# Attention scores from whole q and k in alternating row halves of the array, and products of zeros on TensorE

## What was changed

Scores of all heads are made from whole q and k, one product a unit; units 0, 2 and 4 use rows 0 to 63 of the array, units 1 and 3 rows 64 to 127, in turns, with the units of each half in a bank of their own. The splitting of q and k on ScalarE, VectorE and GpSimd goes, and with it six buffers; there are four buffers of q and k where there were three, and all heads load both copies of q and k. TensorE multiplies zeros eight times before the first scores, and three times at the end of steps 0 to 9. v comes padded in one transfer instead of two, and the loads of v and of the shares and the order of some transfers move. `w_sums` has a place of its own.

```diff
 PCOL = [sum(COL1[:_u]) - sum(COL0[:_u]) for _u in range(UNITS + 1)]
-SLOTS = [(0, 1), (2, 3), (4,)]
+
+
+SLOTS = [(0, 2), (1, 3), (4,)]
+BANK_OF = {u: b for b, units in enumerate(SLOTS) for u in units}
 LOTS = [((0, 1, 2, 3), 0, BANKC), ((4,), BANKC, SEQ)]
 O_COL = [0, SPAN]
 INV_COL = SPAN + DH
...
 S2_ALONE = ALONE - 2
 VBUFS = 2
-
-RAW = 2
-QKBUFS = 3
-
-
-def attention_experts(nc, qk, va, vb, dp, w1, w2, out):
+QKBUFS = 4
+
+IDLE, IDLE_STEP = 8, 3
+
+
+def attention_experts(nc, qk, va, dp, w1, w2, out):
     ctx = ExitStack()
     with ctx:
         def sem(name):
...
         def load_qk(eng, n):
-            back = n - QKBUFS
-            if back >= RAW:
-                eng.wait_ge(q_lo_done, back + 1 - RAW)
-                eng.wait_ge(k_lo_done, back + 1 - RAW)
-            else:
-                need(eng, scores_ready[2], back + 1)
-            rows = DH if n < RAW else P
-            eng.dma_start(qk_raw[n % QKBUFS][0:rows, :], qk[n:n + 1, 0:rows, :].rearrange("a d s -> (a d) s"))\
+            need(eng, scores_ready[2], n - QKBUFS + 1)
+            eng.dma_start(qk_raw[n % QKBUFS][:, :], qk[n:n + 1, :, :].rearrange("a d s -> (a d) s"))\
                .then_inc(qk_in[n % QKBUFS], 16)
         @block.sync
         def _(sp):
             def load_v(n):
                 need(sp, o_ready[1], n - VBUFS + 1)
-                sp.dma_start(v_raw[n % VBUFS][:, 0:VCOLS - DH], va[n:n + 1, :, :]
-                             .rearrange("a p c -> (a p) c")).then_inc(v_in[n % VBUFS], 16)
-                sp.dma_start(v_raw[n % VBUFS][0:LASTQ, VCOLS - DH:VCOLS], vb[n:n + 1, :, :]
-                             .rearrange("a p c -> (a p) c")).then_inc(v_in[n % VBUFS], 16)
+                sp.dma_start(v_raw[n % VBUFS][:, :], va[n:n + 1, :, :].rearrange("a p c -> (a p) c"))\
+                  .then_inc(v_in[n % VBUFS], 16)
             def load_chunk(c):
                 s = c % STAGES
...
             for n in range(QKBUFS):
                 load_qk(sp, n)
-            sp.wait_ge(v_zeroed, VBUFS)
+            sp.dma_start(share[:, :], dp).then_inc(dp_in, 16)
             load_v(0)
+            load_v(1)
             for c in range(STAGES):
                 load_chunk(c)
-            load_qk(sp, QKBUFS)
-            load_v(1)
-            sp.dma_start(share[:, :], dp).then_inc(dp_in, 16)
             for j in range(STEPS):
                 for n in range(len(HOOKS[0])):
                     hook(j - 2, n, piece)
                 if j >= ALONE and (j - ALONE) % HEADS == 0:
                     keep_x((j - ALONE) // HEADS)
+                if j > 2 and live(j - 1):
+                    load_v(j - 1)
                 if live(j - 2):
                     store_inv(j - 2)
-                if j > 2 and live(j - 1):
-                    load_v(j - 1)
-                for c in FIRST_CHUNKS.get(j + 1, ()):
-                    if STAGES <= c and c < CHUNKS:
-                        load_chunk(c)
-                if live(j - 2):
                     load_inv(j - 2)
                 for c in FIRST_CHUNKS.get(j + 1, ()):
-                    if c >= CHUNKS:
+                    if STAGES <= c:
                         load_chunk(c)
             for j in range(STEPS, STEPS + 2):
...
             pool.affine_select(out=dist[:, :], in_=dist[:, :], compare_op=ALU.is_ge, fill=MASKED,
                                base=WINDOW - 1 - P, pattern=[[1, SPAN]], channel_multiplier=-1)\
                 .then_inc(dist_made, 1)
-
-            for i in range(VBUFS):
-                pool.memset(v_raw[i][:, VCOLS - DH:VCOLS], 0.0).then_inc(v_zeroed, 1)
             pool.memset(ident[:, :], 0.0).then_inc(ident_made, 1)
             pool.wait_ge(ident_made, 1)
             pool.affine_select(out=ident[:, :], in_=ident[:, :], compare_op=ALU.not_equal, fill=1.0,
                                base=0, pattern=[[-1, P]], channel_multiplier=1).then_inc(ident_made, 1)
-
-            def q_low(n):
-
-                need(pool, k_lo_done, n - RAW)
-                for c in FIRST_CHUNKS.get(n - 3, ()):
-                    pool.wait_ge(stage_free[c % STAGES], c // STAGES + 1)
-                pool.wait_ge(q_hi_done, n + 1 - RAW)
-                lower = q_stack[n % 2][DH:P, :]
-                pool.tensor_tensor(lower, qk_raw[n % QKBUFS][DH:P, 0:SEQ], lower.bitcast(F32),
-                                   ALU.subtract).then_inc(q_lo_done, 1)
-
-            def k_low(n):
-                pool.wait_ge(k_hi_done, n + 1 - RAW)
-                pool.wait_ge(q_lo_done, n + 1 - RAW)
-                pool.tensor_tensor(k_lo[n % 2][:, :], qk_raw[n % QKBUFS][:, SEQ:2 * SEQ],
-                                   k_hi[n % 2][:, :].bitcast(F32), ALU.subtract).then_inc(k_lo_done, 1)
             def weights_lo(c):
                 s = c % STAGES
...
                     cols = wc_cols(i, q)
                     pool.tensor_tensor(wc_lo[:, cols], src, wc_hi[:, cols].bitcast(F32), ALU.subtract).then_inc(done, 1)
-            pool.wait_ge(ident_made, 2)
             for j in range(STEPS):
-                if live(j + 2) and j + 2 >= RAW:
-                    q_low(j + 2)
-                    k_low(j + 2)
                 for c in FIRST_CHUNKS.get(j, ()):
                     weights_lo(c)
             for e in range(1, NEXP):
...
         @block.scalar
         def _(act):
-            def make_q_hi(n):
-                act.wait_ge(qk_in[n % QKBUFS], (n // QKBUFS + 1) * 16)
-                need(act, scores_ready[2], n - 1)
-                act.activation(q_stack[n % 2][:, :], qk_raw[n % QKBUFS][:, 0:SEQ], ACT.Copy).then_inc(q_hi_done, 1)
-
             def group_hi(r, k):
                 for b in range(2):
...
             def exponents(n):
                 par = n % 2
-                for u in range(UNITS):
-                    act.wait_ge(scores_read[u // 2], n + 1)
+                for u in chain(*SLOTS):
+                    act.wait_ge(scores_read[BANK_OF[u]], n + 1)
                     row = probs[par][0:ROWS[u], PCOL[u]:PCOL[u + 1]]
                     act.activation(row, row, ACT.Exp, bias=neg_max[par][0:ROWS[u], u:u + 1], scale=-1.0,
                                    accum_out=sums[par][0:ROWS[u], u:u + 1]).then_inc(exp_done[u], 1)
...
                     transposed(j - 2)
                 hook(j - 1, 1, piece)
                 hook(j - 1, 2, piece)
-                if live(j + 2) and j + 2 >= max(4, RAW):
-                    make_q_hi(j + 2)
                 if live(j):
                     exponents(j)
-                if RAW <= j + 2 < 4:
-                    make_q_hi(j + 2)
-                if live(j + 4):
-                    load_qk(act, j + 4)
+                if live(j + QKBUFS):
+                    load_qk(act, j + QKBUFS)
                 for c in FIRST_CHUNKS.get(j, ()):
                     weights_hi(c)
                 hook(j, 0, piece)
...
                 dve.scalar_tensor_tensor(ps[:, :], y_later[t % 2][:, :], share[:, own:own + 1], ps[:, :],
                                          ALU.mult, ALU.add).then_inc(acc_later[t % 2], 1)
+            dve.memset(zeros[:, :], 0.0).then_inc(idle_set, 1)
             for i in range(2):
                 dve.memset(sums[i][:, :], 1.0).then_inc(stats_set, 1)
             dve.memset(sums_eps[:, :], 0.0).then_inc(stats_set, 1)
...
                     part = share[:, e * nt:(e + 1) * nt]
                     dve.tensor_tensor(part, part, share_inv[:, :], ALU.mult).then_inc(share_step, 1)
                 dve.wait_ge(share_step, 2 * NEXP + 1)
-
-            def make_k_hi(n):
-                dve.wait_ge(qk_in[n % QKBUFS], (n // QKBUFS + 1) * 16)
-                need(dve, scores_ready[2], n - 1)
-                dve.tensor_copy(k_hi[n % 2][:, :], qk_raw[n % QKBUFS][:, SEQ:2 * SEQ]).then_inc(k_hi_done, 1)
             dve.wait_ge(dist_made, 3)
             for h in range(HEADS):
...
                     add_bias(j, 2)
                 if live(j - 2):
                     keep_inv(j - 2)
-                if live(j + 2) and j + 2 >= RAW:
-                    make_k_hi(j + 2)
                 hook(j - 1, 1, piece)
                 if live(j - 2):
                     transposed(j - 2)
...
                 hook(j - 1, 2, piece)
                 for r, k in group_tiles(j - 1):
                     group_lo(r, k)
-                if j == 2:
+                if j == 1:
                     make_shares()
                 if live(j + 1):
                     add_bias(j + 1, 0)
...
         @block.tensor
         def _(pe):
-            def scores(n, b):
-                par = n % 2
-                if n < RAW:
-                    pe.wait_ge(qk_in[n % QKBUFS], (n // QKBUFS + 1) * 16)
-                else:
-                    pe.wait_ge(q_lo_done, n + 1 - RAW)
-                    pe.wait_ge(k_lo_done, n + 1 - RAW)
-                need(pe, scores_read[b], n)
-                for i, u in enumerate(SLOTS[b]):
-                    k0 = max(u - 1, 0) * P
-                    keys = COL1[u] - COL0[u]
```

(66 more changed lines are left out.)

## The computation

```python
# q, k, v: (4, 8, 576, 64); w1: (4, 512, 1024); w2: (4, 1024, 512)
scores = q @ k.T / sqrt(64) + slope[h] * -abs(i - j)   # per batch and head
scores = where((i - j >= 0) & (i - j < 128), scores, -1e9)
scores = scores - max(scores)
attn = exp(scores) / (sum(exp(scores)) + 1e-9)
x = (attn @ v)            # heads side by side: (2304, 512)
p = domain_probs / (sum(domain_probs) + 1e-9)
out = sum(p[:, e] * (relu(x @ w1[e]) @ w2[e]) for e in range(4))
```

## Where the time went without the edit

| | |
|---|---|
| median of three runs | 917.22 us (914.86 to 917.44) |
| profiled execution, its own time | 923.48 us |
| span of the profiled execution | 921.7 us |
| TensorE busy | 894.9 us (97%) |
| VectorE busy | 521.8 us (57%) |
| ScalarE busy | 370.1 us (40%) |
| GpSimd busy | 178.4 us (19%) |
| granted TensorE clock, mean | 0.983 |

### Its profile

The page is one execution under the profiler, slowest core; times in us unless marked ns, Lnnn a source line. Parts: engine busy times, 40 slices in busy tenths (PEclk is TensorE's granted clock), DMA queues, the critical chain, the costliest instruction groups (busy, mean ns, idle before and its releaser), DMA issues.

```text
span 921.7 us, 14295 instructions
## 1 busy us (share of the span) xinstructions
PE 894.9 (97%) x5032; PEld 802.1 (87%) x5032; DVE 521.8 (57%) x1285; ACT 370.1 (40%) x998; POOL 178.4 (19%) x187
## 2 busy tenths in 40 slices
PE   6788999999999999999999999999999999999998
PEld 4667989889899898989989889899898898998996
DVE  5987787786543454743626827636368267264331
ACT  5666655555242233613506416224165153251320
POOL 4665733332031400000005220000033200000000
PEclk9878999999999999999999999999999999999999
DMA  6466545451131124132124342321242333303102
GB/s 189 154 196 214 163 133 186 128 180 51 57 109 58 53 82 140 46 115 92 58 82 136 92 152 78 115 92 45 82 137 90 115 128 94 113 1 114 58 30 74
DMA packets 58326, 97.46 MB, mean 106 GB/s; under 512 B 8816, under 2 KB 29456, under 8 KB 58256
## 3 DMA queue, kind: packets, MB, share of 16 engines
q1 hardware_dynamic: 54224, 80.03, 27.2%
q10 hardware_dynamic: 4032, 16.52, 5.7%
HBM read 72.85 MB, written 23.67 MB: 105 GB/s over the span
## 4 chain that ended last, share of the span: by engine, by line
PE 83%; DVE 5%; DMA 5%; POOL 3%; issue 2%; ACT 1%; SPq 1%; DVEq 0%; POOLq 0%
PE bank L1146 31%; PE bank L1128 19%; PE bank L1081 11%; PE bank L1090 11%; PE bank L1063 4%; PE bank L1031 3%; PE bank L1048 3%; DMA stage<-w 3%; POOL wc_lo L569 2%; DMA acc_dram<-acc 1%; PE bank L1071 1%; DVE probs L860 1%; DVE sums_eps L874 1%; ACT w_hi L600 0%; DVE acc L813 0%
## 5 line engine op out<-in xcount | busy, mean ns | idle before, releaser
L1128 PE MATMUL bank<-xc_hi,wc_hi 128*128 128x384 f32 x504 | 170.2, 338 | 2.6 <-ACT snap L633 2.4
L1128 PE MATMUL bank<-xc_hi,wc_lo 128*128 128x384 f32 x504 | 169.3, 336 | 0.0
L1146 PE MATMUL bank<-w_hi,hs_hi 128*128 128x512 f32 x432 | 168.3, 390 | 1.0 <-DVE hs_lo L805 1.0
L1128 PE MATMUL bank<-xc_lo,wc_hi 128*128 128x384 f32 x504 | 169.2, 336 | 0.0
L1146 PE MATMUL bank<-w_hi,hs_lo 128*128 128x512 f32 x432 | 168.4, 390 | 0.0
L1146 PE MATMUL bank<-w_lo,hs_hi 128*128 128x512 f32 x432 | 168.3, 390 | 0.0
L633 ACT ACTIVATE snap<-bank 128x384 f32<-128x384 f32 x108 | 52.9, 489 | 229.3 <-PE bank L1128 229.1
L813 DVE SCALAR_TENSOR_TENSOR acc<-bank,share,acc 128x512 f32<-128x512 f32 x54 | 40.4, 748 | 138.8 <-PE bank L1146 138.8
L569 POOL TENSOR_TENSOR wc_lo<-stage,wc_hi 128x256 fp32r<-128x256 f32 x36 | 28.2, 810 | 433.4 <-DVE w_sums L762 433.4
L1128 PEld LDWEIGHTS bank<-xc_hi,wc_hi 128*128 128x128 f32 x504 | 95.1, 189 | 6.0 <-ACT snap L633 3.9
L805 DVE SCALAR_TENSOR_TENSOR hs_lo<-snap,hs_hi 128x384 fp32r<-128x384 f32 x108 | 63.5, 588 | 60.4 <-ACT hs_hi L643 58.8
(11 more groups left out here) (87 smaller groups left out, 1485.2 us busy)
## 6 DMA issues: line engine op xcount, KB each, us to landing
stage<-w SPq DMA_DIRECT2D x128, 128.0 KB, 2.7
qk_raw<-qk ACTq DMA_DIRECT2D x28, 576.0 KB, 4.2
acc_dram<-acc SPq DMA_DIRECT2D x54, 256.0 KB, 2.0
acc<-acc_dram SPq DMA_DIRECT2D x54, 256.0 KB, 2.9
xs<-x_dram SPq DMA_DIRECT2D x16, 768.0 KB, 5.2
inv_bc<-inv_dram SPq DMA_DIRECT2D x32, 144.0 KB, 3.0
x_dram<-x SPq DMA_DIRECT2D x4, 1152.0 KB, 6.1
out<-acc SPq DMA_DIRECT2D x18, 256.0 KB, 2.0
```

The lines of the kernel that those rows point to most:

```text
L1128: last = pe.matmul(ps[:, 0:GROUP], wt[:, w], xt[:, at], start=first and k == 0 and m == 0, stop=k == HALF_K - 1 and m == 2, skip_group_che ...
L1146: last = pe.matmul(y_later[t % 2][:, :], ht[:, h], wt[:, f * DM:(f + 1) * DM], start=at == 0 and m == 0, stop=at == FT - 1 and m == 2)
```

## Timing with the edit

Change in run time: +1.5%.

The changed kernel took 930.75 us (median of four, 926.45 to 935.41) against 917.33 us before in the same set of runs: slower by a ratio of 1.0147, 95% interval 1.0087 to 1.0208. The forecast of 902 us, and its range to 914 us, had it on the wrong side. Both profiled executions are long ones: 935.41 us here is the slowest of the four, and the 923.48 us before are more than any other run of that kernel took (912.76 to 922.87 us in all sets).

What follows compares the result with a forecast made beforehand. The prediction took VectorE as the limit while heads run alone and TensorE beside the experts. It summed 12.5 + 6 - 2 - 2, about 15 us less, to 902 us, range 888 to 914 us.

Steps and rivals of the forecast that it cites:

- the step that failed: Scores beside the expert: first four units stay equal, the unpaired fifth costs 0.1 us more, 2 us over 21 heads.
- the term: Scores beside the expert: split products span 1.10 us, whole ones 1.10 us for 512 columns a half, so four units equal.
- the named rival: Row halves do not overlap, scores cost 1 us more in 21 steps, clock low, zeros lengthen steps: 925 us; slower 0.09.
- the savings: Heads alone: k's cast 0.70 us and about 0.55 us of waiting for GpSimd go, 1.25 us a step, 12.5 us.
- the binding engine: Heads alone, until about 82 us: VectorE is busiest, 9.69 of 10 us; VectorE and ScalarE bind once TensorE's products shorten.
- the forecast's sum for this stage: Heads alone: 12.5 us off VectorE plus 6 us from a higher clock, less 2 us for larger first loads and zeros.
- what was hoped: Heads alone: zeros hold TensorE's clock up, shortening transposes by up to 0.9 us and attention by as much.
- the forecast's 6 us: Heads alone: gain from shorter transposes and attention at a higher clock, counted at a third as VectorE and ScalarE bind.

## Looking back

### Why the prediction was wrong

**The main cause: whole scores cost TensorE 0.8 us more in each step beside the expert, where it has no idle time.** The prediction held that there the scores of a head's first four units would take as long as before and the fifth would cost 0.1 us more, 2 us over 21 heads. That is the step that failed. A step with 24 expert products went from 7.56 to 8.37 us, and the stage from the first expert product to the last attention product from 166.6 to 182.6 us; some 1.4 us of that were a lower clock at its start, the rest the scores. With whole scores put into heads 12 to 31 alone, those beside the expert, the kernel before took 932.1 us (ratio 1.0135), as slow as the whole change (930.75 us, 1.0147); with whole scores and zeros in heads 0 to 11 and the split kept in the others, the stage took 166.3 us and the kernel 913.6 us, a little faster than before (ratio 0.9952).

**How the term was mis-sized.** The forecast set the span of the eight split products of four units, 1.10 us, beside a 1.10 us span of the attention products, which have as many columns in a half of the array as the whole scores. A span of records includes the tail of the last one, which the next work overlaps. That stretch of split scores was followed by a wait, so nothing showed the overlap; one step on, the same eight products take 0.94 us from their start to the next product's start. Whole scores take 1.06 us, and the switch adds to it: TensorE starts them some 0.1 us later than the pace of the products before them would have it, and the first product behind them keeps the second waiting 0.29 us where 0.17 to 0.18 is usual. That is 0.33 us for four units. The fifth unit, unpaired and between two switches, costs 0.46 us more, not 0.1: its scores take 0.47 against 0.26 us, and the gaps ahead and behind make up the rest. What within the engine makes these gaps was not tried.

**The row halves do overlap; the named rival was not the cause.** The forecast's strongest rival was that the two row halves would not work at once, the clock would stay low and the zeros would cost time, 925 us in all. With all units put into one half the four units took 1.71 us instead of 1.06, and the kernel 949.0 us instead of 930.75. The Trainium skill, "TensorE: Matmul & The Clock Gate", section "The mechanism", has matmuls in different row groups run at the same time; the trace agrees, by a factor of 1.6. In one half the 896 columns cost 1.91 ns each against 0.47 ns for a split product's (0.12 us for 256), a factor of 4.1. The Trainium skill, "FP8 and Floating Point Precision", section "TensorE Precision Notes", gives true FP32 four passes through the array; that ratio agrees. So, by these figures, two overlapping halves at best match two split products of full height, and only where the pairing is complete: here 512 columns stood in one half against 384 in the other, and the fifth unit stood alone.

**The alone stage: the savings were right, the binding engine was not.** For the steps ahead of the experts the forecast took 1.25 us a step off VectorE, the engine that it saw as the limit, and counted 12.5 us, and some 6 us from a higher clock less 2 for the zeros and first loads. The cast of k went, and VectorE's small operation on 128x5 sums fell from 738 to 194 ns as GpSimd's subtractions of q and k left; yet the first expert product came only 5.8 us earlier (76.2 against 82.0 us). The diff also moved v and the weight chunks out of the time in which SyncE waits for the store of the softmax sums' inverses to DRAM, and SyncE's queue became the loop that paces a step: from 20 to 76 us it waited 31.0 us for these stores against 10.6 before, and VectorE 13.4 us for the inverses. The forecast read the engines' rows and passed over the order on the transfer queue. With the old order put back into the changed kernel, the first expert product came at 65.5 us, 16.5 us earlier than before. That is the forecast's sum for this stage, but to the tenth it is luck: in the run with whole scores beside the expert alone, where little of this stage was changed, the same mark came at 78.9 us. The kernel took 922.6 us (ratio 1.0041), still slower than before for the scores beside the expert.

**The zeros did what was hoped.** Without them the first expert product came 7.1 us later and the kernel took 939.5 us (ratio 1.022, 1.0177 to 1.0262, against 1.0147, 1.0087 to 1.0208, with them; the intervals touch, so the total shows the gain less surely than the mark). From 20 to 65 us the granted clock was 0.92 with the zeros, 0.85 without them and 0.83 before. That the forecast's 6 us came near is partly luck: it took a 2.10 us row of transposes for every alone step, but the trace before has 2.1 us in six of eleven and 1.2 us in five.

The account by the profiles before and after: 5.8 us gained alone, 16.0 us lost beside, 1.7 us more in the rest, 11.9 us in the span; the medians differ by 13.4 us. With the 78.9 us of that other execution in place of 82.0, the gain alone would be 2.7 us: how much of it is the change's is uncertain by some 3 us, the loss beside is not.

### What to carry to other kernels

Price a change of products in the stage where TensorE is busy throughout, and from start to the next start, not by the span of the records; a small group of unlike products paid here at each switch as well, some 0.1 us on either side. A representation that pays while heads run alone need not pay where TensorE binds: choose it by stage. When an engine is relieved, read the transfer queue's order next, since a queue that waits for a landing with nothing to issue can become the step's loop, as it did here.

### What the runs showed of the hardware that was not expected

A store of only 2.5 KB to DRAM took 3.3 to 4.5 us on the alone stage's chain, from issue to landing, while the loads of q and k ran:

```profile
21.78 3.26 DMA inv_dram<-probs
...
39.03 4.50 DMA inv_dram<-probs
```

A VectorE operation on 128x5 elements that began beside a subtraction on GpSimd ended only with it, in all eight such cases of the kernel before from 30 to 80 us. The one at 59.22 us took 1.42 us and ended with a subtraction of 1.41 us that had begun at 59.21; the one at 37.22 us, between two subtractions, took 0.17 us. The subtractions of the weights held it up too: at 31.13 us it took 0.65 us and ended with one of 0.73 us from 31.04. That is what lies behind the means of 738 ns before and 194 ns after.

And after an idle time of 3.6 to 4.3 us on TensorE the attention products took 1.98 us at a granted clock of 0.50 (1.2 GHz), in place of 1.10 us at 1.00 (2.4 GHz).
